# Attention and two mixtures of experts on one core: routing in three parts, two tables, twenty unread matmuls

## The diff under test

It does six things.

1. The eight first blocks of `w1` have eight buffers (five of them in the room of `w2h`), and SP sends for all eight, and for four blocks of `w2`, before its first `direct_sw`. ScalarE sends for none. `high_w2(3)` to `high_w2(7)` wait for the differences of the blocks whose room they take.
2. The tiles are routed in three parts (9, 4 and 4 tiles). The third sequence's tiles are transposed in steps 248 to 251 and no longer in 251 to 254. VectorE makes the scores of part 0 in step 248, its slots in 251 and 252, those of part 1 in 253 and 254. The count of rows ahead is a running sum (`ahead`) of VectorE for parts 0 and 1, so TensorE needs two matmuls for each of them and one to hand the sum on.
3. Behind step 255 the last four tiles are transposed together into four banks, copied by ScalarE and VectorE (`x2e`), and multiplied together.
4. The table is split: first the row numbers (`place_tok` by `in_slot`, bank 6), from which `src_row` is written, then the weights (`place_lo` by `place_v`, bank 7), which are read only behind the first split weights.
5. `unread(n)` adds `n` matmuls of 512 columns that nobody reads: 4 before the last counts, 12 before the token table, 4 before the weight table.
6. `slot_hidden(0)` waits for the quarters of its split weights one by one. The numbers of the last slot and of its weights are read ahead of the loop of pairs; behind it, the last slot's transposes stand between the halves of the sum before it, and its own sum has its own buffers and bank.

The diff, cut to what the prediction speaks of (`late` is the first tile of part 2):

```diff
         def w1_raw(m):
-            return w1raw_more[:, :] if m == 3 else w1raw[:, m % W1_RING, :]
+            return w1raw_more[:, m, :] if 3 <= m < CF else w1raw[:, m % W1_RING, :]
...
-        GATE_AT = {STEPS - XS + (b + 1) * CF + 3 + j: b * J + j for b in range(B - 1) for j in range(J)}
+        GATE_AT = {STEPS - XS + (b + 1) * CF + (3 if b + 2 < B else 0) + j: b * J + j for b in range(B - 1) for j in range(J)}
         GATE_AT[STEPS - XS + 2 * CF] = NT - 1
-        GATE_ORDER = [GATE_AT[i] for i in sorted(GATE_AT)] + list(range(XT - J, XT))
+        GATE_ORDER = [GATE_AT[i] for i in sorted(GATE_AT)]
+        PARTS = [(0, 2 * J + 1), (2 * J + 1, 3 * J + 1), (3 * J + 1, NT)]
+        LAST = STEPS - XS + (B - 1) * CF
...
-            load_w1(0)
-            load_w1(2)
+            for m in range(CD):
+                load_w1(m)
+            load_w1(4)
             load_w2(0)
+            load_w1(5)
+            load_w1(6)
             load_w2(1)
-            load_w1(4)
+            load_w1(7)
             load_w2(2)
-            direct_sw(0)
-            load_w1(5)
-            direct_sw(1)
-            direct_sw(2)
-            direct_sw(3)
-            load_w1(6)
             load_w2(3)
             for k in range(CD):
+                direct_sw(k)
+            for k in range(CD):
                 store_sw(k)
-            load_w1(7)
             for k in (CD, CD + 1):
                 direct_sw(k)
                 store_sw(k)
...
+            def ranks(part):
+                a, b = PARTS[part]
+                pe.wait_ge(onehot_ready, part + 1)
+                o = PS[:, 1, a * E:b * E]
+                mm(o, lower[:, :], onehot[:, a:b, :].rearrange("p t e -> p (t e)"), start=True, stop=False)
+                mm(o, ones[:, :], ahead[:, a:b, :].rearrange("p t e -> p (t e)"), start=False, stop=True).then_inc(ranks_done, 1)
...
+                if i == STEPS - 2:
+                    late = PARTS[2][0]
+                    pe.wait_ge(onehot_ready, 2)
+                    mm(PS[:, 2, late * E:(NT + 1) * E].rearrange("p (t e) -> p t e", e=E), ones[:, :],
+                       ahead[:, late, :].unsqueeze(1).to_broadcast([P, J + 1, E]), start=True, stop=False)
+                    ranks(1)
                 for fc in states_out_at(i):
                     states_out(e, fc)
...
+                if i == LAST + 1:
+                    pe.wait_ge(onehot_ready, 1)
                 if i - 1 in GATE_AT:
                     gate_logits(GATE_AT[i - 1])
-            for t in range(XT - J, XT + 1):
-                if t < XT:
-                    gate_tile(t)
-                if t > XT - J:
-                    gate_logits(t - 1)
...
-            for k, (t0, t1) in enumerate(PLACE_CHUNKS):
-                pe.wait_ge(places_ready, k + 1)
-                for t in range(t0, t1):
-                    last = mm(PS[:, 2, 0:3 * SLOTS], place_lo[:, t, :], place_v[:, t, :, :], start=(t == 0), stop=(t == NT - 1))
+                if i == LAST + 2:
+                    pe.wait_ge(pool_made, MADE_ALL)
+                    ranks(0)
+            for j in range(J):
+                t = XT - J + j
+                pe.wait_ge(acc_done, (E - 1) * XT + t + 1)
+                for c in range(CD):
+                    last = tr(PS[:, 4 + j, c * P:(c + 1) * P], acc[:, t, c * P:(c + 1) * P], ident[:, :])
+                last.then_inc(x2e_done, 1)
+            for j in range(J):
+                k = NT - J + j
+                pe.wait_ge(x2e_ready[j], 1)
+                for c in range(CD):
+                    last = mm(PS[:, 3, k * 2 * E:(k + 1) * 2 * E], x2e[:, j, c * P:(c + 1) * P], gw2[:, c, :],
+                              start=(c == 0), stop=(c == CD - 1))
...
+            def unread(n):
+                for _ in range(n):
+                    mm(PS[:, 5, :], lower[:, :], place_tok[:, 0:4, :].rearrange("p t n -> p (t n)"), start=True, stop=True)
+            unread(4)
+            pe.wait_ge(onehot_ready, 3)
+            mm(PS[:, 2, late * E:NT * E], lower[:, :], onehot[:, late:NT, :].rearrange("p t e -> p (t e)"), start=False, stop=False)
+            for t in range(late, NT):
+                last = mm(PS[:, 2, (t + 1) * E:(NT + 1) * E].rearrange("p (t e) -> p t e", e=E), ones[:, :],
+                          onehot[:, t, :].unsqueeze(1).to_broadcast([P, NT - t, E]), start=False, stop=(t == NT - 1))
+            last.then_inc(ranks_done, 1)
+            unread(12)
+            for t in range(NT):
+                if t == 0:
+                    pe.wait_ge(places_ready, 1)
+                if t == late:
+                    pe.wait_ge(places_ready, 2)
+                last = mm(PS[:, 6, 0:SLOTS], place_tok[:, t, :], in_slot[:, t, :], start=(t == 0), stop=(t == NT - 1))
+            last.then_inc(table_done, 1)
+            unread(4)
+            pe.wait_ge(weights_ready, 1)
+            for t in range(NT):
+                last = mm(PS[:, 7, 0:2 * SLOTS], place_lo[:, t, :], place_v[:, t, :, :], start=(t == 0), stop=(t == NT - 1))
             last.then_inc(table_done, 1)
 
...
+                if not first:
                     pe.wait_ge(hs_ready, s)
                 hi = pe.snap((load % 2) * (4 * WHALF))
                 lo = pe.snap(hi + WHALF)
                 for c in range(CD):
...
+            def slot_sums(load, fcs, th, tl, bank):
+                hi = pe.snap((load % 2) * (4 * WHALF) + 2 * WHALF)
+                lo = pe.snap(hi + WHALF)
+                for c in fcs:
+                    w_hi = wsplit[:, bass.ds(hi + c * D, D)]
+                    w_lo = wsplit[:, bass.ds(lo + c * D, D)]
+                    mm(PS[:, bank, :], th[:, c, :], w_hi, start=(c == 0), stop=False)
+                    mm(PS[:, bank, :], th[:, c, :], w_lo, start=False, stop=False)
+                    last = mm(PS[:, bank, :], tl[:, c, :], w_hi, start=False, stop=(c == CF - 1))
+                return last
...
+            end = pe.snap(pe.value_load(last_slot[0:1, 0:1], min_val=0, max_val=SLOTS - 4) + 3)
+            next_load, end_load = load_of(end - 1), load_of(end)
             with pe.Fori(0, PAIRS_LOOPED) as k:
...
-            end = pe.value_load(last_slot[0:1, 0:1], min_val=0, max_val=SLOTS - 4) + 3
-            slot_hidden(end, load_of(end))
-            load = load_of(end - 1)
-            slot_output(end - 1, load)
-            load = load_of(end)
+            slot_hidden(end, end_load)
+            pe.wait_ge(split2_lo, next_load * 4 + 4)
+            pe.wait_ge(hsT_lo, end)
+            pe.wait_ge(ys_ready, end - 1)
+            slot_sums(next_load, range(CF // 2), hsTh, hsTl, 5)
             slot_hidden_transposes(end)
-            slot_output(end, load)
+            slot_sums(next_load, range(CF // 2, CF), hsTh, hsTl, 5).then_inc(slot_done, 1)
+            pe.wait_ge(split2_lo, end_load * 4 + 4)
+            pe.wait_ge(hsT_lo, end + 1)
+            slot_sums(end_load, range(CF), end_hsTh, end_hsTl, 6).then_inc(slot_done, 1)
...
+                a, b = PARTS[part]
+                n = b - a
+                lg = PS[:, 3, a * 2 * E:b * 2 * E].rearrange("p (t e) -> p t e", t=n)
+                dve.wait_ge(lg2_done, b)
+                link(V.reduce_max(r_s[:, 0, a:b], lg[:, :, 0:E], AX.X))
+                link(V.tensor_tensor(diff[:, a:b, :], lg[:, :, 0:E], r_s[:, 0, a:b].unsqueeze(2).to_broadcast([P, n, E]), ALU.subtract))
+                link(V.scalar_tensor_tensor(out=work[:, a:b, :], in0=diff[:, a:b, :], scalar=0.0,
+                                            in1=first_score[:, :].unsqueeze(1).to_broadcast([P, n, E]), op0=ALU.is_equal, op1=ALU.mult))
+                link(V.reduce_max(r_s[:, 1, a:b], work[:, a:b, :], AX.X))
+                ins = V.tensor_tensor(onehot[:, a:b, :], work[:, a:b, :], r_s[:, 1, a:b].unsqueeze(2).to_broadcast([P, n, E]), ALU.is_equal)
...
+            def counts_ahead(part):
+                a, b = PARTS[part]
+                for t in range(a + 1, b + 1):
+                    ins = V.tensor_tensor(ahead[:, t, :], ahead[:, t - 1, :].bitcast(F32), picked[:, t - 1, :], ALU.add)
...
+            def place_tokens(part):
+                for t in range(*PARTS[part]):
+                    last = V.tensor_scalar(place_tok[:, t, :], iota_q[:, :], r_s[:, 7, t:t + 1], tok_id[:, t:t + 1],
+                                           ALU.is_equal, ALU.mult)
...
+            def lanes(part):
+                a, b = PARTS[part][0], PARTS[part][1] if part == 0 else NT
+                return V.tensor_scalar(place_lo[:, a:b, :], place_tok[:, a:b, :].bitcast(F32), 0.0, None, ALU.is_gt)
...
+                if i == LAST:
+                    dve.wait_ge(pool_made, MADE_ALL)
+                    link(V.tensor_scalar(ahead[:, 0, :], first_score[:, :], 0.0, None, ALU.mult))
+                    scores(0)
+                    counts_ahead(0)
+                if i == LAST + 3:
+                    places(0)
+                if i == LAST + 4:
+                    lanes(0)
+                if i == LAST + 5:
```

(32 more changed lines are left out.)

189 lines of the change are left out of this document (87 added, 102 removed).

## The program it belongs to

```python
# first mixture, N = 2304 in its own setup; here the 2176 rows of the attention
for e in range(E):
    h = np.maximum(x @ w1[e], 0.0)
    out += P[:, e:e + 1] * (h @ w2[e])
# second mixture
logits = x @ w_gate
e_idx = np.argmax(logits, axis=1)
probs = softmax(logits)
gate_w = probs[np.arange(N), e_idx]
eom = 1.0 / (1.0 + np.exp(-(x @ w_output_gate)))
for e in range(E):
    mask = e_idx == e
    h = np.maximum(x[mask] @ w1[e], 0.0)
    out[mask] = gate_w[mask, None] * eom[mask, e, None] * (h @ w2[e])
```

## Baseline

| | |
|---|---|
| three runs | 1587.93, 1589.41, 1589.81 us |
| median | 1589.41 us |
| profiled execution, its own time | 1587.42 us |
| its span | 1585.7 us |
| TensorE busy | 1537.2 us |
| VectorE, ScalarE busy | 665.1, 493.1 us |
| HBM over the span | 90 GB/s |

### Its profile

How to read it: one execution, slowest core, us unless ns; L and a number is a source line. 1 busy time by engine, 2 the same in 40 slices (tenths; PEclk the granted TensorE clock), 3 DMA queues, 4 the chain that set the end, 5 groups by cost and what they waited for, 6 DMA issues and landing times.

```text
span 1585.7 us, 20540 instructions
## 1 busy us (share of the span) xinstructions
PE 1537.2 (97%) x7280; PEld 1253.9 (79%) x7281; DVE 665.1 (42%) x1065; ACT 493.1 (31%) x827; POOL 59.2 (4%) x81
## 2 busy tenths in 40 slices
PE   6999999999999999999999999999999977999996
PEld 4878778888888888888888888888888866888885
DVE  6555654345333433443343345333422235635221
ACT  5543352224222322332232224222312231534211
POOL 2000000000000000000000000000000001111110
PEclk9999999999999999999999999999999987999998
DMA  8601252223412422232222222312211233533110
GB/s 255 182 17 33 68 185 94 67 67 113 122 59 80 122 78 67 74 113 67 67 93 94 67 67 93 116 51 85 77 29 32 85 133 141 185 109 139 40 46 11
DMA packets 97268, 143.57 MB, mean 91 GB/s; under 512 B 16608, under 2 KB 50400, under 8 KB 97184
## 3 DMA queue, kind: packets, MB, share of 16 engines
q1 hardware_dynamic: 92192, 128.55, 25.5%
q0 software_dynamic: 4160, 12.85, 2.6%
q10 hardware_dynamic: 832, 1.05, 0.2%
HBM read 98.88 MB, written 43.25 MB: 90 GB/s over the span
## 4 chain that ended last, share of the span: by engine, by line
PE 94%; DVE 2%; DMA 1%; issue 1%; ACT 1%; SPq 0%; DVEq 0%; POOL 0%; ACTq 0%; POOLq 0%
PE PS L904 15%; PE PS L905 14%; PE PS L906 14%; PE PS L887 7%; PE PS L889 7%; PE PS L888 7%; PE PS L674 3%; PE PS L1066 2%; PE PS L1089 2%; PE PS L1067 2%; PE PS L1068 2%; PE PS L1091 2%; PE PS L1090 2%; PE PS L1076 1%; PE PS L663 1%; PE PS L946 1%
## 5 line engine op out<-in xcount | busy, mean ns | idle before, releaser
L1566 DVE SCALAR_TENSOR_TENSOR hTl<-PS,hTh 128x512 fp32r<-128x512 f32 x256 | 177.0, 691 | 586.2 <-ACT hTh L1228 586.1
L904 PE MATMUL PS<-w2h,hTh 128*128 128x512 f32 x1024 | 405.1, 396 | 0.0
L906 PE MATMUL PS<-w2h,hTl 128*128 128x512 f32 x1024 | 398.9, 390 | 0.0
L905 PE MATMUL PS<-w2l,hTh 128*128 128x512 f32 x1024 | 398.9, 390 | 0.0
L1228 ACT ACTIVATE hTh<-PS 128x512 fp32r<-128x512 f32 x256 | 153.0, 598 | 686.3 <-PE PS L889 686.3
L904 PEld LDWEIGHTS PS<-w2h,hTh 128*128 128x128 f32 x1024 | 192.2, 188 | 50.1 <-issue 10.5
L906 PEld LDWEIGHTS PS<-w2h,hTl 128*128 128x128 f32 x1024 | 192.2, 188 | 40.8
L905 PEld LDWEIGHTS PS<-w2l,hTh 128*128 128x128 f32 x1024 | 192.4, 188 | 38.1
L887 PE MATMUL PS<-aTh,swh 128*128 128x512 f32 x512 | 201.6, 394 | 6.1 <-DVE swl L1562 3.2
L889 PE MATMUL PS<-aTh,swl 128*128 128x512 f32 x512 | 199.8, 390 | 0.0
L888 PE MATMUL PS<-aTl,swh 128*128 128x512 f32 x512 | 199.8, 390 | 0.0
(11 more groups left out here) (235 smaller groups left out, 1571.6 us busy)
## 6 DMA issues: line engine op xcount, KB each, us to landing
sw_rows<-swout SPq DMA_DIRECT2D x124, 256.0 KB, 3.6
swraw<-sw_rows SPq DMA_DIRECT2D x496, 64.0 KB, 2.2
raw<-in_moe_w SPq DMA_DIRECT2D x10, 2048.0 KB
w1raw<-in_moe_w SPq DMA_DIRECT2D x70, 256.0 KB, 4.0
w2raw<-in_moe_w SPq DMA_DIRECT2D x64, 256.0 KB, 3.3
x_rows<-acc SPq DMA_DIRECT2D x16, 256.0 KB, 2.7
x_in<-in_x POOLq DMA_DIRECT2D x12, 256.0 KB, 5.4
sw_rows<-first_out SPq DMA_DIRECT2D x4, 256.0 KB, 3.8
```

The costliest lines, as they stand in the source:

```text
L904: mm(PS[:, 4 + j, :], hTh[:, i % 2, ts], w2h[:, fc, :], start=(fc == 0), stop=False)
L905: mm(PS[:, 4 + j, :], hTh[:, i % 2, ts], w2l[:, fc, :], start=False, stop=False)
L906: last = mm(PS[:, 4 + j, :], hTl[:, i % 2, ts], w2h[:, fc, :], start=False, stop=(fc == CF - 1))
L1566: V.scalar_tensor_tensor(out=hTl[:, i % 2, :], in0=PS[:, 0, :], scalar=0.0, in1=hTh[:, i % 2, :].bitcast(F32), op0=ALU.max, op1=ALU.subtra ...
```

## Timing with the edit

Run time went down by 0.95%.

The change takes **1574.03 us** (median of 4 runs, 1572.83 to 1575.68), the kernel before 1589.53 beside it (4 runs): ratio 0.9905, 95% interval 0.989 to 0.9921. That is 15.5 us less, where the prediction said 10.6; the time lies in its range (1573.5 to 1583.5), near the low end, and next to the 1575.0 of "everything covered". The two profiled executions, 1587.42 before and 1575.68 after, lie 11.7 apart: that of before was shorter than all its other runs here, that of the change the longest of its four. Ten later runs of the kernel before stand in two groups, four of 1586.4 to 1587.7 us at a mean granted clock of 0.986 or 0.987 and six of 1589.1 to 1591.7 at 0.984 or 0.985, and its first profile (1587.42, clock 0.986) looks like one of the first.

The account below looks back on a forecast made before the run. TensorE, busy 97% of the span, was taken as the bound, so only its waits and slow stretches could be won. Terms summed to -10.6 us, put on the median 1589.41: 1578.8, range 1573.5 to 1583.5.

Parts of the forecast that it names:

- everything covered: Rival, slots and routing: register loads hidden, clock does not fall in the routing; 1575.0 us, chance 0.18.
- The start, -1.1: Start: ScalarE's two waits on first weights go; all of 0.59 us and 0.5 of 1.22 won, between 0 and 1.8.
- My estimate of 0 for blocks 1 and 3 on SP's queue: Start: these loads queue behind others on SP, but ScalarE needs them only after four other copies; cost nothing.
- More work in the steps, +1.35: Steps of the first mixture: five small matmuls +0.55, earlier logits +0.80; fifty added VectorE rows covered, cost 0.
- The rival that ends slower: Steps 248 to 254: VectorE's inserted rows not covered, up to 11.4 us plus 8 of slow stretches; 1598.2, chance 0.03.
- Routing, -8.9 and +0.9: Last output product to slot 0: 8.9 us won by the new order, 0.9 lost to the clock (0 to 1.8).
- So slot 0 starts at +23.0 in place of +31.9: Routing: slot 0's start in us after the last output product, new against before; gives the -8.9.
- Fillers in front of the table: Rival, routing: unread matmuls and token table at half speed, `src_row` waits; about 3 us more, 1581.8, chance 0.16.
- Register loads +1.0 and slow clock +0.5: Slots: five loads pause TensorE 2.37 us ahead of slot 3, two at the end 0.27; slow matmuls behind add 0.5.
- The sign that I had named: Slots: a TensorE pause of over 2 us ahead of slot 3, hardly one ahead of the last, would show the forecast right.
- so TensorE's queue leads by 2.80 - 0.87 - 1.67 = 0.26: Slots: four loads of 0.70 us less transposes and seen pause; the 0.26 us lead prices the loads.
- The end, -4.3: Last slot: 2.7 us of pause goes, last 24 products without slow stretch win 1.6; between -3 and -4.6.

Follow-up runs that it names:

- `after`: The profile of the change itself, against the kernel before: profiled execution 1575.68 us, median of the runs 1574.03 us.
- `control`: The change run again with no edit, against the kernel before: ratio 0.9918 (0.9902 to 0.9935).
- `no_unread`: The change without its twenty unread matmuls: 1575.08 us, 0.9909 (0.9893 to 0.9926) of the kernel before.
- `start_undone`: The change with the start of the kernel before (buffers, order on SP's queue, two loads on ScalarE's queue): 1576.53 us, 0.9923 of the kernel before.

## Looking back

### Why the prediction was right in its direction and 5 us short

**The start, -1.1: too small.** Waits of 3.23 and 1.48 us became 2.33 to 2.37 (2.05 in one) and 0.6 to 0.9, in every profile with the new start. The second is what I let count, but of the first I took 0.5, because behind it the strips must land too, and it was 0.9: the strips had landed 0.24 us after ScalarE was ready for them, so what stood behind the removed wait was not another of the same size. The first product of step 2 came at 37.9 in the mean of eleven profiles with the new start and at 40.1 in three with the old; a wait on `swout` behind it, 0.5 in the mean and up to 1.4, takes some back. Net about -1.6, and -2.5 (1 to 4) by the runs of the start alone. My estimate of 0 for blocks 1 and 3 on SP's queue held.

**More work in the steps, +1.35: right.** From step 2 to the last output product 1248.39 us before and 1249.76 in the change, 0.39 of it a wait on `swout`; in the other profiles without that wait 1249.5 to 1249.8. In the mean of all it is +1.4. VectorE's fifty rows were covered: TensorE shows no wait in steps 248 to 255. The rival that ends slower did not occur.

**Routing, -8.9 and +0.9: the order right, the charge for the clock mis-sized.** The marks came 0.3 to 1.0 us late in the first profile: logits +5.24 (forecast 4.95), scores 6.4 (6.1), pick 10.7 (10.0), `src_row` 15.0 (14.0, and 14.2 in the second profile). Behind `src_row` VectorE needed 8.5 us and not 9.0. Slot 0 came at 23.46, and at 22.6 to 23.8 in the seven profiles of this order, 23.15 in the mean: that is the forecast of 23.0 without the +0.9. To the end of slot 0's products the gain is 9.8 us in the mean (41.7 to 31.9), not 8.0. The step that was off is "So slot 0 starts at +23.0 in place of +31.9", with the +0.9 behind it. Of the 1.8 us, 0.6 is that I took the 31.9 of one execution for what the kernel before takes (31.3, 31.9 and 34.4 in three). The other 1.2 is that I charged the change alone for the clock: the fall came behind the logits and mostly into VectorE's time, and slot 0's own products came out 0.4 shorter than before.

"Fillers in front of the table" was half true: the twelve ran at half speed, 5.33 us, but the table behind them at full speed, and `src_row` lost 0.28 us by it and not 3. In the change the clock was back at about 1302, down again by 1306, and back for good at about 1316; without the unread matmuls it came back only at 1317 (slot 0's products at 0.43 until then). In the change it came back at the end of the twelve, which agrees with what the Trainium skill says in "TensorE: Matmul & The Clock Gate", in its part on the clock gate, that activity releases the half-speed state. They did not keep the clock up, though, as the prediction had read it from that page: it fell ahead of them and again behind them.

**Register loads +1.0 and slow clock +0.5: wrong.** Measured: 1.17 - (1.67 - 0.23) = -0.27, with no more for the first matmuls than before, and no slow products. The sign that I had named, a pause of over 2 us ahead of slot 3, did not come. The step that failed is "so TensorE's queue leads by 2.80 - 0.87 - 1.67 = 0.26". The loop makes ten passes, and with 20 slots two are skipped; those passes cost branches too, and I counted loads alone. With no other load there they still leave 0.23 us idle. By five loads and a pause of 1.17, at 0.62 to 0.72 a load, the lead is 5 x 0.62 - 0.87 - 1.17 = 1.1 to 1.6 us, an estimate. The prediction held the queue of 64 instructions in the Trainium skill, "TensorE: Matmul & The Clock Gate", section on the array's architecture, to be refuted by its rows. They refute only that it covers everything; the lead worked out here, 1.1 to 1.6 us, is five to seven products of 0.23, and no run shows what sets it. Not in the sum at all was that the other slots take 12.29 us each in the change and 12.25 before, some 0.5 us in all; it is in no term of mine, and its cause stays open.

**The end, -4.3: right.** Measured 9.90 to 5.67 from the transposes' or the twelve products' end: -4.2, and 2.6 us of wait plus the slow stretch came back when it was undone.

The sum with what was measured, the slots from the first to the last as +0.1: -1.6 + 1.4 - 9.8 + 0.1 - 4.2 = -14.1, between the -15.5 and -13.5 of the two measurements. So of the 5 us some 3.5 are in the terms (routing 1.8, loads and their slow clock 1.4, start 0.5), all to the same side; the rest is within what two measurements of the change differ by. Against the first profile of before alone the gain is smaller, -11.7, as that execution lies low among its kind. "Everything covered" (1575.0) came nearest, but not for its reasons: its conditions were that the loads are hidden and the clock does not fall in the routing, and a pause of 1.17 us stayed and the clock fell in every profile. That the time lies near it is luck.

### What to carry to other kernels

Two profiles of the unchanged kernel would have shown that its routing takes 31.9 or 34.4 us: where the clock's falls lie on the path of one kernel and in another engine's shade in the other, a single execution's duration is not the kernel's. When a pause is resolved into instructions, count the skipped passes of a loop and their branches too, before a lead or a price is derived from it. And what is added to a kernel's critical engine in waits should be tried without: here the unread matmuls are worth some 0.8 us by the traces and nothing that the times show, and three register loads spread a few lines earlier are worth 1.4 by theirs.

### What was new of the hardware

- The stretch at half clock is not fixed to the program. In the start, from 26 to 32 us, two profiles of the same changed kernel show 0.50 and 0.75 (windows of `after` and `control`):

```profile
26.00:32.00 6.00, 5.78 (x19) 3.70 (x20) 4.14 (x8) 1.83 (x4) 2.26 (x3) 0.50 0.77 274
```

```profile
26.00:32.00 6.00, 6.00 (x27) 4.25 (x28) 4.64 (x8) 2.71 (x6) 2.54 (x3) 0.75 0.75 264
```

- In the slots, a pause of TensorE of 1.14 to 1.17 us ahead of slot 3, behind 0.87 us of transposes, was followed by no product at half speed, nor was one of 1.63 to 1.67 us ahead of the last slot (the three profiles of kernels with the old slots). One of 2.41 us was followed by eight in both kernels that had it, and the 2.6 us at the end by six to eight in four profiles. Between 1.67 and 2.41 nothing was measured there.
- A register load more cost TensorE 0.62 us in the row ahead of the loop (five to seven loads) and 0.72 behind the loop (none to two, and to three).
- A slot whose order of work is the same took 12.29 us in `after`, `control`, `no_unread` and `start_undone` and 12.25 in the other ten profiles, the kernel before among them, the same in slot after slot. The four have the same code in the slots. No run shows the cause.
